# A block of five engine programs opened without the drain of GpSimd at its end

**Profiler page.** One profiled execution on the slowest core, in us unless ns is written; L12 is line 12 of the kernel. 1 busy time (PEld: TensorE's weight loads), 2 busy tenths in 40 slices (PEclk: granted clock), 3 DMA queues, 4 the chain that ended last, 5 costly groups with the idle time before them and its releaser, 6 DMA issues.

```text
span 1057.7 us, 21905 instructions
## 1 busy us (share of the span) xinstructions
PE 906.5 (86%) x7354; PEld 739.1 (70%) x7355; DVE 670.4 (63%) x1963; ACT 307.2 (29%) x629; POOL 289.8 (27%) x393
## 2 busy tenths in 40 slices
PE   4899999934599999999998634999999999998995
PEld 3787778733488888888887523868686767687884
DVE  5757565766466666666665667777676868674440
ACT  2544444603422222222221103223232222233230
POOL 5843333202012211111111105050515141423501
PEclk9999999955799999999999855999999999998998
DMA  9685774633201111111110123414141414164100
GB/s 195 111 178 114 157 142 112 183 147 103 98 21 50 41 49 40 40 40 40 40 40 31 35 82 110 160 51 169 56 165 61 160 62 159 62 230 149 34 28 30
DMA packets 46144, 99.80 MB, mean 94 GB/s; under 512 B 7264, under 2 KB 19600, under 8 KB 45952
## 3 DMA queue, kind: packets, MB, share of 16 engines
q1 hardware_dynamic: 27344, 61.64, 19.8%
q0 software_dynamic: 8048, 26.30, 8.2%
q10 hardware_dynamic: 10688, 11.01, 5.0%
HBM read 79.33 MB, written 19.61 MB: 94 GB/s over the span
## 4 chain that ended last, share of the span: by engine, by line
PE 67%; DVE 18%; POOL 4%; issue 4%; ACT 3%; DMA 2%; DVEq 0%; ACTq 0%; SPq 0%; POOLq 0%
PE bank L816 25%; PE bank L965 11%; PE bank L979 8%; PE bank L726 4%; PE bank L707 3%; POOL slot_hot L672 3%; PE bank L915 2%; DVE w_low L1745 2%; PE bank L767 2%; PE bank L840 2%; PE bank L744 2%; PE bank L716 2%; DVE xl L1749 1%; ACT xh L1109 1%; DVE ge L1612 1%
## 5 line engine op out<-in xcount | busy, mean ns | idle before, releaser
L1482 DVE SCALAR_TENSOR_TENSOR bank<-y,wg 128x512 f32<-128x512 f32 x192 | 126.8, 724 | 4.9 <-ACT y L1186 2.2
L672 POOL TENSOR_SCALAR slot_hot<-iota_l,mlo 128x128 bf16<-128x128 f32 x96 | 72.0, 765 | 208.2 <-DVE mlo L1717 208.2
L965 PE MATMUL bank<-xh,w_high 128*128 128x384 f32 x256 | 94.5, 369 | 16.3 <-DVE hl L1735 9.1
L816 PE MATMUL bank<-w_high,xh 128*128 x200 | 83.6, 418 | 13.3 <-DVE gates L1464 10.6
L965 PE MATMUL bank<-xl,w_high 128*128 128x384 f32 x256 | 88.3, 345 | 0.0
L965 PE MATMUL bank<-xh,w_low 128*128 128x384 f32 x256 | 88.3, 345 | 0.0
L620 POOL DMA_INDIRECT y_rows<-y,sidx x24 | 24.0, 1001 | 229.8 <-DVE bank L1482 229.8
L1109 ACT ACTIVATE hh<-bank 128x512 fp32r<-128x512 f32 x48 | 26.1, 596 | 200.6 <-PE bank L840 200.6
L979 PE MATMUL bank<-w_high,hh 128*128 128x512 f32 x192 | 83.0, 433 | 0.0
L816 PE MATMUL bank<-w_high,hh 128*128 x192 | 78.8, 411 | 4.5 <-DVE hl L1471 4.5
L816 PE MATMUL bank<-w_low,xh 128*128 x200 | 80.7, 403 | 0.0
(11 more groups left out here) (315 smaller groups left out, 1930.6 us busy)
## 6 DMA issues: line engine op xcount, KB each, us to landing
w_landed<-in_moe_w SPq DMA_DIRECT2D x16, 2048.0 KB, 9.7
va<-in_v_win SPq DMA_DIRECT2D x16, 585.0 KB, 6.6
raw_w<-in_moe_w SPq DMA_DIRECT2D x4, 2048.0 KB, 12.2
k_raw<-in_k SPq DMA_DIRECT2D x16, 384.0 KB, 9.5
q_eye<-in_q ACTq DMA_DIRECT2D x16, 384.0 KB, 7.5
x_rows<-x ACTq DMA_DIRECT2D x12, 384.0 KB, 10.0
wg<-in_moe_w_gate SPq DMA_DIRECT2D x1, 2048.0 KB, 26.5
x_rows<-x SPq DMA_DIRECT2D x4, 387.0 KB, 7.0
```

The lines of the kernel that those rows point to most:

```text
L672: last = g.tensor_scalar(slot_hot[:, j, :], iota_l[:, :], mlo[:, j:j + 1], None, ALU.is_equal)
L816: last_mm[0] = mm(ps, lhs[a][:, c, :], rhs[b](c), start=c == 0 and t == 0, stop=c == n - 1 and t == 2)
L965: last = mm(bank[fc % 2][:, 0:CAP], w[:, q % 2, c, f], a[:, c, :], start=c == 0 and t == 0, stop=c == KC - 1 and t == 2)
L1482: stt(bank[6 + e % 2][:, :], y[:, 0:DM], 1.0, wg2[:, e, :], ALU.mult, ALU.mult, accum_out=y[:, DM + e:DM + e + 1]).then_inc(l2_out, 1)
```

**Old kernel.**

- time, median of 3 runs: 1050.9 us (1046.81 to 1051.39)
- span of the profiled execution: 1057.7 us
- mean granted TensorE clock, profiled execution: 0.925 of full speed
- TensorE busy: 906.5 us (86%)
- VectorE busy: 670.4 us (63%)
- ScalarE busy: 307.2 us (29%)
- GpSimd busy: 289.8 us (27%)
- chain of waits, share of the span by engine: PE 67%, DVE 18%, POOL 4%, issue 4%, ACT 3%, DMA 2%

**Computes.**

```python
# attention: 4 x 8 heads, 768 positions, head size 64 -> x [3072, 512]
# first layer: e = argmax(x @ w_gate + bias[modality]); x = gate * (relu(x @ w1[e]) @ w2[e])
def _moe2_ref(x, w_gate, w1, w2):
    N, D = x.shape                       # 3072, 512
    E = w_gate.shape[1]                  # 8
    cap = N // E                         # 384
    logits = x @ w_gate
    order = np.argsort(-logits.flatten())
    assigned, counts = -np.ones(N, dtype=np.int64), np.zeros(E, dtype=np.int64)
    for idx in order:                    # greedy, highest logit first
        tok, e = int(idx) // E, int(idx) % E
        if assigned[tok] >= 0 or counts[e] >= cap:
            continue
        assigned[tok] = e
        counts[e] += 1
    out = np.zeros((N, D), dtype=np.float32)
    for e in range(E):
        mask = assigned == e
        h = np.maximum(x[mask] @ w1[e], 0.0)
        out[mask] = h @ w2[e]
    return out
```

**Modification.** The block that holds all five programs is opened with a flag that leaves out GpSimd's drain at its end. The programs themselves are as before, the three waits for the output stores at the end of GpSimd's among them.

```diff
@@ -416,7 +416,7 @@
                 element(b, lambda f, m, *args: f(b, *args))
             element(B - 1, lambda f, m, *args: f(B - 1, *args) if m < UNITS else None)
 
-        block = ctx.enter_context(nc.Block())
+        block = ctx.enter_context(nc.Block(no_gpsimd_drain=True))
 
         @block.sync
         def _(sp):
```

**Forecast.** The prediction took GpSimd's DRAIN at the block's end as what all engines wait for: 1050.9 - 8.1 = 1042.8 us, 0.77% less. It gave no range, but not much larger a gain, possibly smaller; in the counter-case about 1050 us.

**Effect.** Faster: a run takes 0.74% less time than it did.

The changed kernel takes 1043.93 us (median of 20 runs, 1038.31 to 1053.84); the kernel before took 1051.57 us beside it (20 runs, 1046.77 to 1061.29). The ratio is 0.9926, 95% interval 0.9904 to 0.9947: 7.6 us less, where 8.1 were forecast. The ratio and its interval are taken over all the runs and are not exactly the quotient of the two medians; that holds for the ratios further down too.

What follows compares the result with a forecast made beforehand.

Steps and rivals of the forecast that it cites:

- The sum: At the program's end: removing GpSimd's DRAIN takes 8.1 us off the timed median, 1050.9 - 8.1 = 1042.8 us, 0.77% less.
- some 8.3 us lie between the end of the stores' wait and the end of the span: At the program's end: only about 8.3 us lie there, so the loss cannot come out much larger.
- the change adds nothing: At the block's end: the change only removes GpSimd's DRAIN and moves no instruction ahead of the stores' waits.
- The 1049.4 us up to there stay: From the start to GpSimd's DRAIN: this stretch is unchanged, leaving a profiled span of 1049.6 us.
- The way to the other side: Behind the closing events: GpSimd's owed indirect-DMA work still falls in the timed interval; gain 0 to 2 us, chance not given.

**Why the prediction was right.**

**Main cause.** The block's end held a DRAIN of GpSimd's queue of 8.08 us, begun at 1049.4 us, 0.3 us after the wait for the last output store, while every other engine had been through its own drain by 1046.3 and no transfer was under way after 1048.75. It was the only thing the program waited for, so leaving it out took its length off the end. From the stores' wait to the end of the span 8.6 us became 0.4, and the median fell from 1051.57 to 1043.93 us, 7.6 us, ratio 0.9926 (0.9904 to 0.9947). With the drain alone written back by hand, and the block otherwise closed as in the change, it lasted 8.08 us again and the ratio to the kernel before was 0.9989 (0.9959 to 1.002).

**The sum.** The forecast took the drain's row as it stands, 8.08 us, off the median of 1050.9 and came to 1042.8, a ratio of 0.992. The measured 1043.93 us is 1.1 us above that, and the forecast ratio lies within the interval of the measured one. The 0.5 us by which the medians moved less than 8.1 are no finding: the interval leaves room for a gain of some 5.6 to 10.1 us, since single executions of one kernel spread over 14.5 us. That the medians agree with the row to 0.5 us is partly luck; what carries the mechanism are the drain's row, its absence after, and the run with the drain put back.

**Two small slips, neither of which moved the sum.** The forecast said that some 8.3 us lie between the end of the stores' wait and the end of the span; that is the stretch from the drain's start (1057.7 - 1049.4), and from the stores' wait it is 8.6. And it said that the change adds nothing: each of the other four engines got one semaphore event more, 17 to 51 ns long, long before GpSimd came to its own end.

**"The 1049.4 us up to there stay."** In the profiled executions they did not: the stores' wait came 4.4 us earlier after. The programs are unchanged, 1.6 of the 4.4 us are TensorE at a mean granted clock of 1.00 instead of 0.96 in the last 42 us, and two profiles of the changed kernel itself have this wait at 1044.7 and at 1036.1 us. What moved the other 2.8 us is not shown. A profile that contained the drain even had a shorter span (1044.6 us) than the first one without (1045.1). To take the difference of two spans, 12.6 us, as the effect would have been too much by more than half; the term to use was the row's length.

**The way to the other side.** It said that the 8 us might be work owed for GpSimd's indirect DMA, due again behind the closing events. The first half holds. Six drains set along the program took 41, 311, 4146, 4944, 289 and 46 ns with 0, 3, 50, 45, 3 and 0 DMAs of GpSimd since the one before: some 80 ns for each DMA (8080 / 101 = 80 in the block's drain), once the 1.25 us in which the fourth was held by a store still executing are taken off. The second half fell: the kernel took 7.6 us less, and the time of an execution is 1.7 to 1.8 us over its span in all 20 executions without the drain as in the 10 with it by hand (1046.9 against 1045.1, and 1046.35 against 1044.6, in the profiled ones), so nothing came due within the timed interval. The drain that opens the program is 169 ns long in both kernels, so none of it shows there either, though the trace does not tell what ran before it. What the debt consists of, and whether something settles it between two executions, stays open.

**A second test of the cause.** With the block's own drain kept, and one drain more in a pause of GpSimd 40 us ahead of the end, the early drain took 9.06 us, all but the first 1.26 of them inside a 25.8 us wait. The one at the end fell to 0.29 us, and the kernel took 1044.60 us, ratio 0.9934, beside 1044.47 us for the change and 1052.37 for the kernel before. The change had a ratio of 0.9945 there. So it is the drain's place on the path that costs, and its length goes by how many DMAs GpSimd has issued since the last one.

**What to carry to other kernels.**

The rows of busy time and the chain of waits do not name a drain: look at the end of the program for a gap between the last landing and the last instruction, and at the line of the block for drains, since this one was 8 of 1051 us. Where GpSimd issues many DMAs and its program already waits for every store, as here, leaving out the block's GpSimd drain is worth trying; if it is to stay, one placed in an earlier idle wait of GpSimd left a last one of 0.3 us and gained the same within the noise. No run here shows what leaving it out does to a program that does not wait for its stores, or to one that is followed by other work on GpSimd. Its price can be told ahead from the number of GpSimd's DMAs, about 0.08 us each here, and it is best judged by its own row, because spans of single executions scatter by more than it.

**What the runs showed of the hardware.**

- GpSimd's drain grows with the number of DMAs that GpSimd has issued since its last drain: 41 ns with none, 289 and 311 ns with 3, 4146 ns with 50, 8080 ns with 101. GpSimd's other instructions do not show in it: 127 instructions with 3 DMAs among them left 311 ns, 104 with 50 DMAs among them 4146 ns. Kind and size made little difference in the one pair that can be compared: three direct ones with 24, 256.5 and 96 KB left 311 ns, three indirect stores of 128 rows 289 ns.
- It does not shrink with time: the three direct DMAs were issued by 44 us and each landed within 11.1 us of its issue, and they still stood in the drain at 224.6 us. It does not wait for data either: no packet moved while 8.08 us of it ran.
- SyncE's drain shows nothing of the kind. It issued 61 DMAs in the kernel before, the last at 966.94 us, and its drain took 134 ns:

```profile
L116 SPq DRAIN  x1: 134/134/134, 967.4 to 967.4; - x1
```

- The drains of the computing engines other than GpSimd last until that engine's last work is done, and no longer: TensorE's began at 1041.3 and took 4.31 us, to 1045.6, where the last matmul ends (1045.15 + 0.40); ScalarE's 0.63 us cover its last eviction of 0.60 us. GpSimd's last instruction was over at 1047.4, 2 us before its drain began, and the drain took 8.08 us all the same.
- The Trainium skill, "VectorE: DVE Perf Modes", section "The DRAIN you can't avoid", puts the drains that the runtime sets before and behind a kernel at about 12 ns on all five engines. The drains here belong to the program itself. Those that open it (source L1843) took 7 to 10 ns on four engines, near that figure, and 169 ns on GpSimd; those that close it took from 134 ns on SyncE to 8.08 us on GpSimd. So the page's figure says nothing about a drain at the end of a block, and the row has to be read.
- The Trainium skill, "DMA: Bandwidth & Descriptors", section "SWDGE vs HWDGE vs iDMA", says that for a DMA issued from GpSimd its own cores compute the descriptors and append them to rings. That GpSimd's drain grows with such DMAs and SyncE's does not would fit this, but no run here shows what the 80 ns are spent on.
